# 32 transposes ahead of the first scores, the first weight chunk loaded earlier, and an addition moved from VectorE to ScalarE

## The chip, the core and the metric

The kernel runs on one core of a Trainium2 chip. The metric is the device time of one execution in microseconds (us), median of a few runs; less is better. A core has TensorE (PE in the profile; its weight loads are PEld), VectorE (DVE), ScalarE (ACT), GpSimd (POOL) and SyncE (SP, which here only starts DMA transfers). Each engine works through its own list of instructions in order; semaphores tie the lists together.

## The reference

Causal attention with a decay, followed by two feed-forward layers. All is float32.

```python
scores = scale * q @ k.T                    # 4 batches, 8 heads, 576 tokens, head size 64
cum = cumsum(log(clip(f, 1e-4, 1.0)))       # decay per head and token
scores = where(causal, -1e9, scores + cum[:, None] - cum[None, :])
attn = exp(scores - max(scores))
attn = attn / (sum(attn) + 1e-9)            # the sum that the change touches
x = attn @ v                                # then heads side by side: 2304 tokens x 512
h = x @ w_in;  g = max(h, 0) + alpha * min(h, 0);   x = g @ w_out      # d_ff = 2048
h = x @ w_in2; g = 0 if h <= -1, h if h >= 1, else (h + 1)**2 / 4;     y = g @ w_out2
```

## The kernel before

Products are done in a split form: each float32 operand is held as a rounded high part ("hi") and a remainder ("lo"), and three matmuls (hi times hi, hi times lo, lo times hi) are summed in PSUM. ScalarE makes the high parts (or, for the first layer's weights, a converting DMA started by GpSimd does), GpSimd and VectorE make the remainders.

The 32 (batch, head) pairs are each cut in two passes over the tokens, 64 passes in eight sets of eight heads (`ORDER`, `shape_of`). A pass n is a chain over four engines:

- "high", "low": split q and k (ScalarE, GpSimd); "score": matmuls into `ps_s` (TensorE), in two or three tiles
- "reduce": mask and row minimum of the negated scores (VectorE, L924); "exp": exponential with the row sum in `rsum` (ScalarE, L809)
- "rden": sum plus EPS and its reciprocal (VectorE, L929 and L931); "norm": scale the rows (GpSimd, L1097)
- "turn": transposes (TensorE, L670); "evacuate" and "pt_low": high part and remainder of the turned rows (ScalarE L815, VectorE L935)
- "value": matmuls with v (TensorE, L684 for the first set, L695 for the others); "fetch", "join": the result to SBUF (ScalarE L820, VectorE L943)

The first set (set 0, passes 0 to 7, 256 tokens each) has nothing of the feed-forward layer beside it, since that needs its result. From set 1 on, the blocks of layer 1 (`block_steps`: 16 hidden chunks and 4 outputs) are interleaved with the passes on every engine. `first_units` is the first piece of that layer; it follows set 0. Layer 2 follows with no attention beside it.

What order the steps stand in on each engine is set by numbers: each step has a due time (`WHEN`, and `SET0_EVERY`, `W1_AHEAD`, `X_LOAD` and the like), `layer1_steps` sorts all steps by it, and each engine takes its own steps from that one list. A due time is no wait: only the order comes from it.

Ahead of the list each engine has a few steps written out by hand. SyncE starts the loads of f, of q, k and v of the first heads, then (when VectorE has the decay sums, `s_cum_lo`) eight small transfers that copy the decay rows of heads 0 to 7 into place (L573), then the first weight chunk `w_raw` (L551) and the rest of q, k, v. TensorE does one transpose of the identity (L752) and then waits for pass 0. A weight chunk c is complete when VectorE has made its remainder ("w_low", L1003), which waits for both copies of that chunk.

Of the kernel before, what the change touches and what calls it, by code (L numbers as in the profile page):

```python
# [40 lines left out]
FMIN, EPS = 1e-4, 1e-9  # L41
# [82 lines left out]
def tiles(n):  # L124

    return sum(len(shape_of(k).tiles) for k in range(n))
# [23 lines left out]


W_SEMS = 8
W1_FIRST = 4
SPLIT_AT = (HALF - 1, HALF - 2)
X2_SPLIT = ("out", 0, 0)
# [45 lines left out]
def split_step(T, step):  # L201
# [3 lines left out]
    if T == NBLK + 1 - half and 0 <= at < HALF:  # L205
# [6 lines left out]

WHEN = [
    {
        "low": [-3.258], "score": [-2.332, -2.24], "reduce": [-1.498, -1.348], "exp": [-1.57, -1.37],
        "rden": [-1.226], "norm": [-1.066], "turn": [-0.663], "evacuate": [-0.183], "pt_low": [0.183],
        "v_low": [-1.272], "value": [0.113], "fetch": [0.553], "join": [0.843], "high": [-3.622], "v_high": [-1.48],
    },
    {
        "load_qk": [-3.693], "load_cum": [-2.91], "load_v": [-1.285], "high": [-2.223], "low": [-2.633],  # L220
# [27 lines left out]

PER_BLOCK = len(block_steps())
TABLE = (0, 1, 2, 2, 3, 4, 3, 4)  # L250
SET0_LAST = -1.719
SET0_EVERY = 2.494
FIRST = (3, -3.247, -3.334, -3.277, -3.277, -3.547, -3.277)
EVERY = (2.9, 3.7, 3.75, 3.75, 3.75, 3.75, 3.75)
SLOT = (2.7, 2.85, 2.849, 2.855, 2.849, 2.849, 2.849)
W1_BEFORE = 0.636
W1_LAG = 0.399
W1_AHEAD = 3.294
W1_HIGH_AHEAD = 4.269
W1_LATER = 0.327  # L260
W1_LATER_EVERY = 1.33
W1_LATER_LAG = 1.04
ACTIVATE = 0.905
G_HIGH = 1.693
G_LOW = 2.327
SUM = 0.799
X_LOAD = (5.42, 1.93)
X_HIGH = (4.693, 1.111)
X_LOW = (4.477, 0.213)
Y_STORE = 0.879  # L270


def pass_steps(n):
# [9 lines left out]
def layer1_steps():  # L283
# [19 lines left out]
    for c in range(FC):  # L303
        if c < W1_FIRST:
            time, lag = SET0_LAST - (H - (H * c + H // 2) / W1_FIRST + W1_BEFORE) * SET0_EVERY, W1_LAG * SET0_EVERY
# [7 lines left out]
def attention_feed_forward(nc, qk, v, f, w1, w2, alpha, out):  # L313
# [7 lines left out]
    with ExitStack() as ctx:  # L321
# [14 lines left out]
        ident = sb("ident", [P, P])  # L336
# [41 lines left out]
        rsum = sb("rsum", [P, 2, QT])  # L378
        rden = sb("rden", [P, 2, QT])
# [3 lines left out]
        ps_u = ctx.enter_context(nc.psum_tensor("ps_u", [P, 2, 512], F32))  # L383
# [20 lines left out]
        s_score, s_ttr, s_exp = sem("score_ready"), sem("score_reduced"), sem("exp_ready")  # L404
        s_den, s_rden, s_norm = sem("den_ready"), sem("rden_ready"), sem("prob_ready")
# [68 lines left out]
        def _(sp):  # L474
# [71 lines left out]
            def load_w1(c):  # L546
                if c >= W_SEMS:
                    w_low_wait(sp, c - W_SEMS)
                if c >= HOME:
                    sp.wait_ge(s_pv, groups(c - HOME + 1))  # L550
                sp.dma_start(w_raw[:, c, :], w1[c, :, :]).then_inc(s_w[c % W_SEMS], 16)  # L551

            def load_w2(c):

                sp.wait_ge(s_u, UNITS * NBLK + (HALF + KC if c < HALF else UNITS))
                if c >= W_SEMS:
                    sp.wait_ge(s_whi, c - W_SEMS + 1)
# [3 lines left out]
            def load_qk_first(g):  # L561
                n0, n1 = QK_GROUPS[g]
                sp.dma_start(first_raw[0:D, HOME + n0:HOME + n1, 2 * SPLIT_X:4 * SPLIT_X],
                             qk[n0:n1, 0:D, 0:2 * SPLIT_X].rearrange("h p s -> p h s")).then_inc(s_qk0[g], 16)

            def load_v_first(g):
                n0, n1 = V_GROUPS[g]
                kt = SPLIT_X // P
                sp.dma_start(w_raw[:, HOME + n0:HOME + n1, kt * D:2 * kt * D],
                             v[n0:n1, :, 0:kt, :].rearrange("h p k d -> p h (k d)")).then_inc(s_v0[g], 16)  # L570
# [6 lines left out]
            load_qk_first(0)  # L577
            load_v_first(0)
            load_qk_first(1)
            sp.wait_ge(s_cum_lo, 1)  # L580
            for n in range(H):
                rows_first(n)
            load_w1(0)
            load_qk_first(2)
            load_v_first(1)
            sp.dma_start(alpha_sb[:, :], alpha).then_inc(s_alpha, 16)

            for what in layer1_steps():
# [41 lines left out]
        def _(pe):  # L630
# [146 lines left out]
        def _(act):  # L777
            def attention_step(what):
                kind, n, i = what
                shape, buf = shape_of(n), n % 2  # L780
                qw = shape.q1 - shape.q0
                if kind == "high" and n < H:
                    act.wait_ge(s_qk0[group_of(QK_GROUPS, n)], 16)
                    nc.scalar.activation(qk_home(n)[0:D, 0:2 * SPLIT_X], first_raw[0:D, HOME + n, 2 * SPLIT_X:4 * SPLIT_X],
                                         ACT.Copy).then_inc(s_qkhi0, 1)
                if kind == "high" and n >= H:
                    act.wait_ge(s_qk_in[buf], 16 * ((n - H) // 2 + 1))
                    if n >= H + 2:
                        act.wait_ge(s_score, tiles(n - 1))
                    nc.scalar.activation(hi[:, buf, QW:QW + shape.kw], qk_raw[:, buf, qw:qw + shape.kw], ACT.Copy)  # L790
                    nc.scalar.activation(hi[0:D, buf, QW - qw:QW], qk_raw[0:D, buf, 0:qw], ACT.Copy).then_inc(s_qkhi, 1)  # L791
                    nc.scalar.activation(lo[D:2 * D, buf, QW - qw:QW], qk_raw[D:2 * D, buf, 0:qw], ACT.Copy).then_inc(s_qhi, 1)
                if kind == "v_high" and n < H:
                    act.wait_ge(s_v0[group_of(V_GROUPS, n)], 16)
                    half = SPLIT_X // P * D
                    nc.scalar.activation(v_home(n)[:, 0:half], w_raw[:, HOME + n, half:2 * half], ACT.Copy).then_inc(s_vhi0, 1)
                if kind == "v_high" and n >= H:
                    act.wait_ge(s_v_in, 16 * (n + 1 - H))
                    if n >= H + 2:
                        act.wait_ge(s_pv, groups(n - 1))  # L800
                    kt = (shape.kw + P - 1) // P
                    nc.scalar.activation(v_st[:, buf, 0:kt, 0:D], v_raw[:, 0:kt, :], ACT.Copy).then_inc(s_vhi, 1)
                if kind == "exp":
                    act.wait_ge(s_ttr, tiles(n) + i + 1)
                    if i == 0:
                        ge(act, s_norm, n - 1)
                    t, at = prob[:, buf, shape.off[i]:shape.off[i] + KEYS[shape.tiles[i]]], shape.tiles[i]

                    nc.scalar.activation(t, t, ACT.Exp, bias=nmax[:, buf, at:at + 1], scale=-1.0,  # L809
                                         accum_out=rsum[:, buf, at:at + 1]).then_inc(s_exp, 1)  # L810
                if kind == "evacuate":
                    G, (c0, c1) = groups(n) + i, span_of(shape, i)
                    act.wait_ge(s_tr, G + 1)
                    ge(act, s_pv, G - 1)
                    nc.scalar.activation(pt[:, G % 2, 0, c0:c1], ps_t[:, G % 2, c0:c1], ACT.Copy).then_inc(s_pthi, 1)  # L815
                if kind == "fetch":
                    act.wait_ge(s_pv, groups(n + 1))
                    if n < H:
                        rows = slice(D * (n % 2), D * (n % 2) + D)
                        nc.scalar.activation(x_hi[rows, n % H // 2, 0:qw], ps_o[0:D, buf, 0:qw], ACT.Copy).then_inc(s_ocopy, 1)  # L820
                        return
                    if n >= H + 2:
                        act.wait_ge(s_xst[(n - 2) % H], 16 * ((n - 2) // H))
                    else:
                        ge(act, s_join, n - 1)

                    nc.scalar.activation(x_head[:, buf, 0:qw], ps_o[D:2 * D, buf, 0:qw], ACT.Copy).then_inc(s_ocopy, 1)
# [77 lines left out]
        def _(dve):  # L905
            def attention_step(what):
                kind, n, i = what
                shape, buf = shape_of(n), n % 2
# [15 lines left out]
                    nc.vector.tensor_tensor_reduce(out=t, in0=sc, in1=mask, scale=-SCALE, scalar=3.0e38, op0=ALU.add, op1=ALU.min,  # L924
                                                   accum_out=nmax[:, buf, at:at + 1]).then_inc(s_ttr, 1)
                if kind == "rden":
                    dve.wait_ge(s_exp, tiles(n + 1))
                    i0, i1 = shape.tiles[0], shape.tiles[-1] + 1
                    nc.vector.tensor_scalar(rden[:, buf, i0:i1], rsum[:, buf, i0:i1], EPS, None, ALU.add).then_inc(s_den, 1)  # L929
                    dve.wait_ge(s_den, n + 1)  # L930
                    nc.vector.reciprocal(rden[:, buf, i0:i1], rden[:, buf, i0:i1]).then_inc(s_rden, 1)  # L931
                if kind == "pt_low":
                    G, (c0, c1) = groups(n) + i, span_of(shape, i)
                    dve.wait_ge(s_pthi, G + 1)
# [101 lines left out]
            for what in layer1_steps():  # L1036
# [3 lines left out]
                elif what[0] == "activate":  # L1040
                    T, half, i = what[1:]
# [174 lines left out]
```

## Time and profile before

| | us |
|---|---|
| median of three runs | 1032.13 (1030.61 to 1032.67) |
| profiled execution, whole time | 1031.82 |
| its span (first to last instruction) | 1030.0 |
| TensorE busy in the span | 1006.6 (98%) |
| VectorE, ScalarE, GpSimd busy | 567.1, 467.9, 555.6 |
| chain of waits: share of TensorE | 92% |

The share of busy time hides where the rest lies: from 100 us on TensorE is busy 927.03 of 930 us. Its idle time is almost all in the first tenth of the span, where the first set of passes runs alone.

### The profile page before, as it was taken

To read this page: it belongs to the slowest core of one execution; us is meant where nothing else is said; L and a number is where in the kernel's file an instruction comes from. 1 tells how busy PE (TensorE), PEld (TensorE's weight loads), DVE (VectorE), ACT (ScalarE), POOL (GpSimd) and SP (SyncE) were. 2 spreads that over 40 slices of the span, in tenths; PEclk is the share of its full clock that TensorE was granted. 3 is DMA by queue.
4 is the path that set the end of the run, shared out by engine and by line. 5 is a ranking of instruction groups with operands and counts; after the bars stand their busy time and mean duration, and the time that the engine had idled before them with its cause. 6 is when DMAs were issued, how large, how long until landed. Compare 5 with 4: busy or idle time off the path is not lost.

```text
span 1030.0 us, 17564 instructions
## 1 busy us (share of the span) xinstructions
PE 1006.6 (98%) x6289; PEld 924.7 (90%) x6289; DVE 567.1 (55%) x1454; ACT 467.9 (45%) x1086; POOL 555.6 (54%) x553
## 2 busy tenths in 40 slices
PE   5889999999999999999999999999999999999999
PEld 3779999999999999999999998888888888888898
DVE  7588666566565566566656456552433525243355
ACT  5546777666565565666654242431312214132222
POOL 6687877786675775777765545632414214231322
PEclk9999999999999999999999999999999999999999
DMA  7496422411332332322321244011001101100010
GB/s 221 142 314 204 142 68 73 130 56 40 92 96 53 99 92 72 106 77 53 119 70 37 72 164 186 1 37 45 1 1 41 41 0 41 41 0 0 20 42 21
DMA packets 43147, 80.09 MB, mean 78 GB/s; under 512 B 4480, under 2 KB 25024, under 8 KB 43072
## 3 DMA queue, kind: packets, MB, share of 16 engines
q1 hardware_dynamic: 40768, 70.73, 22.0%
q0 software_dynamic: 2304, 8.39, 2.5%
q8 instruction: 44, 0.72, 0.3%
q14 instruction: 31, 0.25, 0.1%
HBM read 65.31 MB, written 13.78 MB: 77 GB/s over the span
## 4 chain that ended last, share of the span: by engine, by line
PE 92%; DVE 4%; issue 1%; DMA 1%; ACT 1%; SPq 1%; POOL 0%; DVEq 0%; ACTq 0%
PE ps_u L715 28%; PE ps_u L729 28%; PE ps_s L729 10%; PE ps_s L715 10%; PE ps_t L670 5%; PE ps_o L695 3%; PE ps_s L657 3%; PE ps_s L655 2%; PE ps_o L691 1%; DVE w_lo L1003 1%; PE ps_o L684 1%; DMA qk_raw<-qk 1%; DVE rden L929 1%; DVE g_tmp L959 0%; DVE pt L935 0%
## 5 line engine op out<-in xcount | busy, mean ns | idle before, releaser
L1114 POOL TENSOR_TENSOR g_lo<-g_tmp,g_hi 128x288 fp32r<-128x288 f32 (+3 forms) x208 | 198.3, 959 | 326.5 <-ACT g_hi L844 326.5
L729 PE MATMUL ps_u<-g_hi,w_hi 128*128 128x288 f32 (+3 forms) x672 | 214.4, 319 | 0.8 <-DVE y_sum L984 0.4
L715 PE MATMUL ps_u<-x_hi,w_hi 128*128 128x288 f32 (+3 forms) x664 | 213.1, 321 | 1.1 <-DVE g_tmp L961 1.1
L729 PE MATMUL ps_u<-g_hi,w_lo 128*128 128x288 f32 (+3 forms) x672 | 210.7, 313 | 0.0
L729 PE MATMUL ps_u<-g_lo,w_hi 128*128 128x288 f32 (+3 forms) x672 | 210.6, 313 | 0.0
L715 PE MATMUL ps_u<-x_hi,w_lo 128*128 128x288 f32 (+3 forms) x664 | 209.0, 315 | 0.0
L715 PE MATMUL ps_u<-x_lo,w_hi 128*128 128x288 f32 (+3 forms) x664 | 208.9, 315 | 0.0
L849 ACT ACTIVATE g_tmp<-g_tmp,half_col 128x512 f32<-128x512 f32 (+1 forms) x80 | 54.6, 682 | 282.1 <-DVE g_tmp L970 282.1
L1097 POOL TENSOR_TENSOR prob<-prob,rden 128x512 f32<-128x512 f32 (+3 forms) x160 | 127.0, 819 | 86.2 <-DVE rden L931 86.1
L729 PEld LDWEIGHTS ps_u<-g_hi,w_hi 128*128 128x128 f32 x672 | 126.4, 188 | 7.5 <-DVE y_sum L986 0.7
L715 PEld LDWEIGHTS ps_u<-x_hi,w_hi 128*128 128x128 f32 x664 | 125.5, 189 | 8.2 <-DVE g_tmp L961 1.9
L729 PEld LDWEIGHTS ps_u<-g_lo,w_hi 128*128 128x128 f32 x672 | 126.5, 188 | 6.0
L729 PEld LDWEIGHTS ps_u<-g_hi,w_lo 128*128 128x128 f32 x672 | 126.3, 188 | 5.7
L715 PEld LDWEIGHTS ps_u<-x_lo,w_hi 128*128 128x128 f32 x664 | 125.6, 189 | 6.1
L844 ACT ACTIVATE g_hi<-g_tmp 128x288 fp32r<-128x288 f32 (+3 forms) x208 | 102.1, 492 | 62.9 <-DVE g_tmp L961 57.5
L715 PEld LDWEIGHTS ps_u<-x_hi,w_lo 128*128 128x128 f32 x664 | 125.4, 189 | 5.7
L1081 POOL TENSOR_TENSOR lo<-qk_raw,hi 64x768 fp32r<-64x768 f32 (+2 forms) x56 | 102.8, 1836 | 21.3 <-ACT hi L791 21.1
L809 ACT ACTIVATE prob<-prob,nmax 128x512 f32<-128x512 f32 (+3 forms) x160 | 96.0, 600 | 27.2 <-DVE nmax L924 26.1
L924 DVE CUSTOM_DVE_ANT_0 prob<-ps_s,causal 128x512 f32<-128x512 f32 (+3 forms) x160 | 83.8, 539 | 34.9 <-issue 34.6
L815 ACT ACTIVATE pt<-ps_t 128x384 fp32r<-128x384 f32 (+2 forms) x128 | 63.5, 501 | 78.7 <-PE ps_t L670 61.2
L959 DVE TENSOR_SCALAR g_tmp<-ps_u,alpha_sb 128x288 f32<-128x288 f32 (+2 forms) x128 | 66.0, 515 | 59.1 <-PE ps_u L715 54.4
L935 DVE TENSOR_TENSOR pt<-ps_t,pt 128x384 fp32r<-128x384 f32 (+2 forms) x128 | 71.3, 568 | 28.6 <-ACT pt L815 28.2
(94 smaller groups left out, 1783.4 us busy)
## 6 DMA issues: line engine op xcount, KB each, us to landing
w_raw<-w SPq DMA_DIRECT2D x32, 512.0 KB, 6.2
qk_raw<-qk SPq DMA_DIRECT2D x32, 384.0 KB, 3.3
w_hi<-w POOLq DMA_DIRECT2D x16, 512.0 KB, 5.5
qk_raw<-qk SPq DMA_DIRECT2D x16, 448.0 KB, 3.5
v_raw<-v SPq DMA_DIRECT2D x32, 160.0 KB, 2.3
y<-y_sum SPq DMA_DIRECT2D x4, 1024.0 KB, 4.4
x_raw<-y_scratch SPq DMA_DIRECT2D x4, 768.0 KB, 4.4
y_scratch<-y_sum SPq DMA_DIRECT2D x4, 576.0 KB, 3.6
```

The source lines that it names most:

```text
L715: last = nc.tensor.matmul(unit_bank(T, u), w[:, fc, P * k:P * k + P], x[:, k, 0:n], start=(k == 0 and x is xh and w is w_hi), stop=(k == K ...
L729: last = nc.tensor.matmul(unit_bank(T, u), w[:, fc, DM + P * m:DM + P * m + P], x[:, c, 0:n], start=(c == 0 and w is w_hi and x is gh), st ...
L809: nc.scalar.activation(t, t, ACT.Exp, bias=nmax[:, buf, at:at + 1], scale=-1.0, accum_out=rsum[:, buf, at:at + 1]).then_inc(s_exp, 1)
L815: nc.scalar.activation(pt[:, G % 2, 0, c0:c1], ps_t[:, G % 2, c0:c1], ACT.Copy).then_inc(s_pthi, 1)
L844: nc.scalar.activation(gh[:, fc % HALF, 0:w], gt[:, fc % RING, 0:w], ACT.Copy).then_inc(s_ghi, 1)
L849: nc.scalar.activation(t, t, ACT.Square, bias=half_col[:, 0:1], scale=0.5).then_inc(s_sq, 1)
L924: nc.vector.tensor_tensor_reduce(out=t, in0=sc, in1=mask, scale=-SCALE, scalar=3.0e38, op0=ALU.add, op1=ALU.min, accum_out=nmax[:, buf, at ...
L935: nc.vector.tensor_tensor(pt[:, G % 2, 1, c0:c1], ps_t[:, G % 2, c0:c1], pt[:, G % 2, 0, c0:c1].bitcast(F32), ALU.subtract).then_inc(s_ptl ...
L959: nc.vector.tensor_scalar(t, hid, 0.0, alpha_sb[:, fc:fc + 1], ALU.min, ALU.mult).then_inc(s_m, 1)
L1081: nc.gpsimd.tensor_tensor(lo[0:D, buf, QW - qw:QW + shape.kw], qk_raw[0:D, buf, 0:qw + shape.kw], hi[0:D, buf, QW - qw:QW + shape.kw].bitc ...
L1097: last = nc.gpsimd.tensor_tensor(t, t, rden[:, buf, at:at + 1].to_broadcast([P, KEYS[at]]), ALU.mult)
L1114: nc.gpsimd.tensor_tensor(gl[:, fc % HALF, 0:w], gt[:, fc % RING, 0:w], gh[:, fc % HALF, 0:w].bitcast(F32), ALU.subtract).then_inc(s_glo, 1)
```

## The change

Five things. TensorE does 32 more transposes of the identity into `ps_u` after the one it did already (`keep_busy`). SyncE starts the load of weight chunk 0 ahead of the wait for the decay sums, and starts the last q, k and v loads of set 0 after two of the eight small row transfers and not after all eight. ScalarE adds EPS to the row sums right after the last exponential of a pass, in place, and VectorE keeps only the reciprocal. And the numbers of the due times are set anew, which moves steps on ScalarE, VectorE, SyncE and GpSimd.

```diff
+BUSY_START = 32
@@ WHEN, first table (set 0); the other tables are unchanged
-        "low": [-3.258], "score": [-2.332, -2.24], "reduce": [-1.498, -1.348], "exp": [-1.57, -1.37],
+        "low": [-3.258], "score": [-2.036, -1.944], "reduce": [-1.528, -1.387], "exp": [-1.533, -1.333],
...
-SET0_EVERY = 2.494
+SET0_EVERY = 2.554
...
@@ SyncE
             load_qk_first(1)
+            load_w1(0)
             sp.wait_ge(s_cum_lo, 1)
             for n in range(H):
                 rows_first(n)
-            load_w1(0)
-            load_qk_first(2)
-            load_v_first(1)
+                if n == 1:
+                    load_qk_first(2)
+                    load_v_first(1)
@@ TensorE, after the transpose of L752
+                for k in range(count):
+                    nc.tensor.transpose(ps_u[:, k % 2, 0:P], ident[:, :], ident[:, :])
+            keep_busy(BUSY_START)
@@ ScalarE, step "exp"
+                    if i == len(shape.tiles) - 1:
+                        i0, i1 = shape.tiles[0], shape.tiles[-1] + 1
+                        act.wait_ge(s_exp, tiles(n + 1))
+                        nc.scalar.activation(rsum[:, buf, i0:i1], rsum[:, buf, i0:i1], ACT.Copy, bias=EPS).then_inc(s_den, 1)
@@ VectorE, step "rden"
-                    dve.wait_ge(s_exp, tiles(n + 1))
+                    dve.wait_ge(s_den, n + 1)
                     i0, i1 = shape.tiles[0], shape.tiles[-1] + 1
-                    nc.vector.tensor_scalar(rden[:, buf, i0:i1], rsum[:, buf, i0:i1], EPS, None, ALU.add).then_inc(s_den, 1)
-                    dve.wait_ge(s_den, n + 1)
-                    nc.vector.reciprocal(rden[:, buf, i0:i1], rden[:, buf, i0:i1]).then_inc(s_rden, 1)
+                    nc.vector.reciprocal(rden[:, buf, i0:i1], rsum[:, buf, i0:i1]).then_inc(s_rden, 1)
```

TensorE's list is the same as before but for the 32 transposes. On SyncE, the start of the list before:

```order
L563 DMA first_raw<-qk 64x3x512
L573 DMA w_hi<-cum_parts 2x1x256 x8
L551 DMA w_raw<-w 128x1024
L563 DMA first_raw<-qk 64x3x512
L569 DMA w_raw<-v 128x5x128
```

And after the change (`w_raw<-w` is weight chunk 0, `w_hi<-cum_parts` a decay row, `first_raw<-qk` q and k of three heads):

```order
L564 DMA first_raw<-qk 64x3x512
L552 DMA w_raw<-w 128x1024
L574 DMA w_hi<-cum_parts 2x1x256 x2
L564 DMA first_raw<-qk 64x3x512
L570 DMA w_raw<-v 128x5x128
L574 DMA w_hi<-cum_parts 2x1x256 x6
```

The weight chunk has moved ahead of the wait and of all eight rows; six rows have moved behind the q, k and v loads.

On ScalarE, the list before from the last exponentials of pass 1 to the end of pass 2's (`prob,rsum<-prob,nmax` is an exponential, `x_hi<-ps_o` the fetch of pass 0, `pt<-ps_t` an evacuation, `w_lo<-w_raw` a high part of v):

```order
L815 ACTIVATE pt<-ps_t 128x384
L784 ACTIVATE w_hi<-first_raw 64x512
L809 ACTIVATE prob,rsum<-prob,nmax 128x128
L796 ACTIVATE w_lo<-w_raw 128x128
L820 ACTIVATE x_hi<-ps_o 64x256
L809 ACTIVATE prob,rsum<-prob,nmax 128x256
L815 ACTIVATE pt<-ps_t 128x384
```

And after:

```order
L827 ACTIVATE pt<-ps_t 128x384
L792 ACTIVATE w_hi<-first_raw 64x512
L817 ACTIVATE prob,rsum<-prob,nmax 128x128
L817 ACTIVATE prob,rsum<-prob,nmax 128x256
L822 ACTIVATE rsum<-rsum 128x2
L832 ACTIVATE x_hi<-ps_o 64x256
L804 ACTIVATE w_lo<-w_raw 128x128
L827 ACTIVATE pt<-ps_t 128x384
```

The second exponential of a pass no longer stands behind the fetch of an earlier one, and the new addition stands behind it. The same holds for passes 2 to 7.

## Rows read from the trace of the kernel before

**Rows 1.** The page: span, TensorE's busy time, granted clock by slice, weight loads.

```profile
span 1030.0 us, 17564 instructions
...
PE 1006.6 (98%) x6289; PEld 924.7 (90%) x6289; DVE 567.1 (55%) x1454; ACT 467.9 (45%) x1086; POOL 555.6 (54%) x553
...
PEclk9999999999999999999999999999999999999999
...
w_raw<-w SPq DMA_DIRECT2D x32, 512.0 KB, 6.2
```

**Rows 2.** Stretches from:to; busy us (instructions) per engine, granted clock, DMA.

```profile
8.60:48.60 40.00, 33.36 (x125) 25.45 (x125) 27.40 (x94) 19.28 (x63) 27.42 (x39) 1.00 0.58 182
48.60:70.00 21.40, 17.22 (x117) 16.39 (x116) 16.77 (x39) 10.68 (x33) 15.15 (x21) 0.92 0.95 332
...
100.00:1030.00 930.00, 927.03 (x5819) 855.00 (x5817) 490.64 (x1238) 414.03 (x924) 487.33 (x455) 1.00 0.20 62
```

**Rows 3.** Timeline of TensorE: start, us, what, [idle before, releaser].

```profile
1.64 0.45 PE L752 MATMUL ps_o<-ident 128*128 128x128 f32 x1 [1.64 <-POOL ident L1133]
8.60 0.65 PE L648 MATMUL ps_s<-w_hi 64*128 64x128 f32 x2 [6.51 <-POOL w_hi L1076]
...
14.86 0.90 PE L670 MATMUL ps_t<-ident,prob 128*128 128x128 f32 x3 [1.37 <-POOL prob L1097]
...
18.76 1.19 PE L684 MATMUL ps_o<-pt,w_lo 128*64 128x256 f32 x6 [0.75 <-DVE pt L935]
```

**Rows 4.** Waits of TensorE, whole span: us in total, times, longest.

```profile
PE ps_o L684 <- DVE pt L935: 5.0, 6, 2.0
PE ps_o L695 <- DVE pt L935: 3.5, 2, 2.9
```

**Rows 5.** Timeline of TensorE in the first units of layer 1.

```profile
49.54 0.41 PE L745 MATMUL ps_u<-x_lo,w_hi 128*128 128x256 f32 x1
49.75 0.41 PE L745 MATMUL ps_u<-x_hi,w_lo 128*128 128x256 f32 x1
...
51.33 0.27 PE L745 MATMUL ps_u<-x_hi,w_lo 128*128 128x256 f32 x1
51.44 0.28 PE L745 MATMUL ps_u<-x_hi,w_hi 128*128 128x256 f32 x1
```

**Rows 6.** Stretches, as in rows 2: the clock falls and rises.

```profile
64.60:64.80 0.20, 0.20 (x3) 0.20 (x2) 0.20 (x1) 0.20 (x2) 0.00 (x0) 0.50 0.94 318
...
67.80:68.00 0.20, 0.20 (x3) 0.20 (x3) 0.20 (x1) 0.20 (x2) 0.20 (x1) 0.64 0.50 205
```

**Rows 7.** Timeline of ScalarE.

```profile
6.16 0.30 ACT L876 ACTIVATE warm<-half_col 128x1 f32<-128x1 f32 x2
...
11.48 0.29 ACT L796 ACTIVATE w_lo<-w_raw 128x128 fp32r<-128x128 f32 x1
...
20.27 0.50 ACT L809 ACTIVATE prob<-prob,nmax 128x256 f32<-128x256 f32 x1
```

**Rows 8.** Timeline of VectorE.

```profile
12.30 1.26 DVE L929 TENSOR_SCALAR rden<-rsum 128x2 f32<-128x2 f32 x1 [0.90 <-ACT prob L809]
...
14.96 1.43 DVE L1003 TENSOR_TENSOR w_lo<-w_raw,w_hi 128x1024 fp32r<-128x1024 f32 x1 [0.64 <-DMA w_raw<-w]
16.31 1.65 DVE L929 TENSOR_SCALAR rden<-rsum 128x2 f32<-128x2 f32 x1
...
58.84 1.41 DVE L929 TENSOR_SCALAR rden<-rsum 128x2 f32<-128x2 f32 x1 [0.67 <-ACT prob L809]
```

**Rows 9.** The addition L929 over the span: ns min/median/max.

```profile
L929 DVE TENSOR_SCALAR rden<-rsum x64: 156/169/1649, 12.3 to 553.5; 128x2 f32<-128x2 f32 x32, 128x3 f32<-128x3 f32 x32
```

**Rows 10.** Timeline of GpSimd around the addition of pass 0.

```profile
12.26 1.27 POOL L1076 TENSOR_TENSOR w_hi<-first_raw,w_hi 64x512 fp32r<-64x512 f32 x1
13.84 0.97 POOL L1097 TENSOR_TENSOR prob<-prob,rden 128x128 f32<-128x128 f32 x2 [0.31 <-DVE rden L931]
```

**Rows 11.** Timeline of SyncE's DMA queue: the eight row transfers.

```profile
5.98 5.02 SPq L573 DMA_DIRECT2D w_hi<-cum_parts  x8
```

More of the change, by code:

```diff
@@ L214 @@
     {
-        "low": [-3.258], "score": [-2.332, -2.24], "reduce": [-1.498, -1.348], "exp": [-1.57, -1.37],
-        "rden": [-1.226], "norm": [-1.066], "turn": [-0.663], "evacuate": [-0.183], "pt_low": [0.183],
-        "v_low": [-1.272], "value": [0.113], "fetch": [0.553], "join": [0.843], "high": [-3.622], "v_high": [-1.48],
+        "low": [-3.258], "score": [-2.036, -1.944], "reduce": [-1.528, -1.387], "exp": [-1.533, -1.333],
+        "rden": [-1.226], "norm": [-1.042], "turn": [-0.631], "evacuate": [0.166], "pt_low": [0.196],
+        "v_low": [-1.29], "value": [0.124], "fetch": [0.723], "join": [0.747], "high": [-3.654], "v_high": [-1.871],
     },
@@ L250 @@
 TABLE = (0, 1, 2, 2, 3, 4, 3, 4)
-SET0_LAST = -1.719
-SET0_EVERY = 2.494
+SET0_LAST = -1.648
+SET0_EVERY = 2.554
 FIRST = (3, -3.247, -3.334, -3.277, -3.277, -3.547, -3.277)
@@ L255 @@
 SLOT = (2.7, 2.85, 2.849, 2.855, 2.849, 2.849, 2.849)
[L256 to L259, printed above, removed]
+W1_BEFORE = 0.744
+W1_LAG = 0.376
+W1_AHEAD = 3.616
+W1_HIGH_AHEAD = 4.217
 W1_LATER = 0.327
-W1_LATER_EVERY = 1.33
-W1_LATER_LAG = 1.04
+W1_LATER_EVERY = 1.336
+W1_LATER_LAG = 1.086
 ACTIVATE = 0.905
 G_HIGH = 1.693
[L265 to L270, printed above, removed]
+G_LOW = 2.395
+SUM = 0.77
+X_LOAD = (5.773, 1.709)
+X_HIGH = (4.693, 1.339)
+X_LOW = (4.482, 0.21)
+Y_STORE = 0.946
 def pass_steps(n):
@@ L752, in _, with keep_busy @@
             nc.tensor.transpose(ps_o[:, 0, 0:P], ident[:, :], ident[:, :]).then_inc(s_u, UNITS)
+            def keep_busy(count):
+                for k in range(count):
+                    nc.tensor.transpose(ps_u[:, k % 2, 0:P], ident[:, :], ident[:, :])
+            keep_busy(BUSY_START)
             pe.wait_ge(s_const, 1)
```

## The prediction

> **What bounds the kernel now.** I read the page first, then stretches of the span, then the waits and the timeline of the stretch that stood out. The page shows TensorE busy for 1006.6 of 1030.0 us [rows 1], so 23.4 us of idle time is all that better ordering could win, beside time that TensorE works at a low clock. The stretches show where it lies: from 100 us on TensorE is busy 927.03 of 930 us, so nothing after 100 us can give more than 3 us; from 8.60 to 48.60, while set 0 runs alone, it is busy 33.36 of 40 us and idle 6.64; from 48.60 to 70 it is idle 4.2 [rows 2]. Ahead of 8.60 it has nothing to do.
>
> The waits name the causes. Six times TensorE waits for the remainder of the turned rows before a value step of set 0, 5.0 us in total [rows 4], and once 1.37 us for the scaled rows of pass 0 [rows 3]. After set 0 one wait of 2.9 us stands out (a value step of pass 8, L695).
>
> The third thing to see is the clock, and here the row of granted clock misleads. It reads 9 everywhere in the page [rows 1] and 1.00 from 8.60 to 48.60 [rows 2]. But at 49.5 us matmuls of one form start 0.21 us apart, and at 51.4 us 0.11 us apart [rows 5]. 256 columns in 0.21 us is 1.2 GHz, in 0.11 us 2.4 GHz. So all of set 0 ran at the low level, and the record starts only with a first change. It rose between 49.8 and 51.3 us, after the dense full-size matmuls of the first units had run since 48.6 us; it fell again by 64.6 us (0.50), after TensorE had stood idle 2.9 us, and was back by 68 us [rows 4, 6]. The 33.36 us of TensorE in set 0 would be about half of that at the high level.
>
> **The change part by part.**
>
> *The 32 transposes.* The three transposes of a pass take 0.90 us with their end, and start about 0.22 us apart at the low clock (0.90 us less the 0.45 us that the single one at 1.64 took, over two) [rows 3]. So 32 take 32 x 0.22 = 7.0 us. They follow the transpose that started at 1.64 us, so they end at about 8.9 us if the clock stays low. The first score started at 8.60 us, released by GpSimd [rows 3]; it comes 0.3 us later. If the clock rises among them they end before 8.6 us and cost nothing. They write `ps_u`, which nobody else uses before the first units.
>
> What they may bring is the clock. In this trace the clock did not rise in 40 us of set 0, in which TensorE was busy 83% of the time (33.36 of 40) with small scores, values with 64 columns, and transposes; it rose only under dense full matmuls [rows 2, 5]. The three transposes of a pass never stood alone, so no row says whether 32 of them in a row do it. And once up, it would have to stay up while TensorE does 16.7 us of work spread over some 30 us, more idle than busy; the one fall of the trace came after an idle gap of 2.9 us [rows 4, 6]. I take the clock as unchanged in set 0, with 0 us from it, and the other ends as rivals.
>
> The Trainium skill ("TensorE: Matmul & The Clock Gate", Part 4: PE-mode transpose) speaks against this edit: the full clock "doesn't engage for transpose-mode (it doesn't count as PE-busy the same way)". No run here shows it yet. By that rule the result is my forecast; with transposes that count like other matmuls it would be one of the two rivals below.
>
> *Weight chunk 0 sooner.* VectorE stood idle 0.64 us at 14.96 for this transfer, since SyncE had spent 5.0 us on eight row transfers before it [rows 8, 11]; that wait goes. What can it cost? The first two rows must land before the first score, and now 512 KB stand in front of them. Such a load lands 6.2 us after its issue [rows 1]; issued at 3.3 us (four issues at 0.63 us from 0.8 us on, by the 5.02 us of eight) [rows 11] it lands at 9.5 us, and if the rows must wait for all of it the first score comes 0.9 us late. Since they were issued at 6 us and were in place by 8.6 us, I take 0, with 0.9 as the bad end.
>
> *The addition on ScalarE.* On VectorE it takes 0.17 us at the median but up to 1.65 us [rows 9]. The long ones end with a GpSimd instruction: the one at 12.30 ends at 13.56, when GpSimd's L1076 ended at 13.53, and only then could GpSimd scale the rows, at 13.84 [rows 8, 10]. So this small instruction cannot start while GpSimd runs. The reciprocal never did that. In the stretch of set 0 the additions cost VectorE 1.26, 1.65 and six more; each delays the remainder that TensorE waits for. On ScalarE the nearest row is an instruction of one column, two in 0.30 us, so 0.2 us [rows 7]; the other end is an exponential, 0.50 us. I take 0.2 us, and 0.25 with the wait for its own exponential. It stands behind the exponential on which the chain depends anyhow, so a pass whose addition was unhindered (0.17) loses 0.1 us, one that was held gains up to 1.4 us.
>
> *The new order.* ScalarE had the second exponential of pass 2 behind the fetch of pass 0, which waits for TensorE's value step; it ran at 20.27, after that value step had ended at 19.95 [rows 3, 7]. Now it stands ahead. The high part of v of head 0, at 11.48 between two exponentials [rows 7], moves ahead too, which clears ScalarE by 0.2 us and lets GpSimd do L1076 earlier, so the rows of pass 0 are scaled at about 13.1 us and not 13.84. TensorE's own order is unchanged.
>
> *Sum for set 0.* TensorE's 33.36 us of work stay. Of its 6.64 us idle, these remain: 0.4 of the 1.37 before the first turn (its scores end at 13.8, the scaled rows come about 14.1 with the later first score), 1.2 of the longest wait of 2.0 (no scores stand between turn and value there, so the copy by ScalarE and the subtraction by VectorE are bare), 0.4 of the last, 0.3 between the first two scores, 0.3 for what I overlook. That is 2.6 us, so 4.0 go; less 0.3 for the late first score: 3.7 us.
>
> *Behind set 0.* The addition at 58.84 took 1.41 us [rows 8] with the remainder for pass 8 three steps behind it; at 0.2 us the wait of 2.9 us becomes 1.7. If that is short enough, the clock does not fall: about 3.3 us at half rate (64.6 to 67.9) [rows 6] cost 1.7 us. I count 1.2 and half of 1.7, together 2.0 us. In the saturated part from 100 us the 48 additions are hidden on both engines (ScalarE is busy 414 of 930 us), and I count 0.
>
> Total 5.7 us. The profiled execution took 1031.82 us (span 1030.0), so 1026.1; the median of the runs is 0.3 above it, so **1026.4 us**.
>
> **Rivals.**
>
> *The clock rises with the transposes and stays up through set 0.* TensorE then needs 16.7 us for set 0 and is no longer the bound. GpSimd is: it works 27.42 us in those 40 us, VectorE 27.40 with its held additions [rows 2]. With gaps I take 30 us, so 10 us less, 1 us more for the first units that ran at the low level until about 51 us, and 2.0 behind: 13 us, 1019 us. For it: continuous work raised the clock once. Against it: TensorE would be half idle.
>
> *It rises and falls back after the first passes.* Only the first two scores and a turn go at double rate, 1 us of their path, beside no late first score: 1025 us.
>
> *The gain is lost again.* The passes come earlier but the weights do not: between 48.6 and 70 us the DMA engines are busy 95% [rows 2], and twelve chunks still have to come. If the transfers end when they ended, 48.6 to 100 us stretches by what set 0 gave, and about 1.5 us are left: 1030.6 us. Against it: no step of VectorE waited for a weight chunk there, and the loads are issued when the passes free their buffers, so they move along.
>
> *Slower: the additions on ScalarE lengthen the path of the 48 later passes.* Each addition stands in front of a copy of turned rows for the value step of an earlier pass. If that copy is late by 0.25 us and TensorE has nothing else ready, 48 x 0.25 = 12 us are added: 1038 us. It decides from 0.12 us a pass (5.7 / 48). Against it: ScalarE is 55% idle there, and other blocks' matmuls stand between.
>
> **How the numbers follow.** Forecast 0.47; clock stays up 0.17; rises and falls 0.18; gain lost 0.11; slower 0.07. The likeliest case gives 1026.4 us. The range reaches down to 1018 to take in the high clock, and up to 1031 to take in the lost gain; the unknown costs (0.9 us for the rows, 0.5 for the addition) lie within it. A measurement tells 0.2%, about 2 us, from no change. Faster than that are the first three cases, less a part of the forecast's lower tail: 0.82 less 0.01, rounded to 0.82 with a little of the fourth; same 0.11; slower 0.07.
>
> **What would show it.** Right: transposes 0.22 us apart to about 8.9 us; scores of set 0 as long as before (0.65 us for the pair); the first turn near 14.1 to 14.4 us; no value step of set 0 but the seventh waiting over 0.7 us; first units near 45 us; reciprocals at 0.17 us without a long addition before them. Wrong: score pairs of half that length in set 0, a first score after 9.2 us, or TensorE idle for more than 2 us after 100 us more than before.

## The result: 2.6 us less, where 5.7 were forecast

| | before | after |
|---|---|---|
| median | 1032.12 us (20 runs, 1030.32 to 1033.02) | 1029.48 us (20 runs, 1027.51 to 1031.75) |
| ratio to before | | 0.9978 (95% interval 0.9972 to 0.9985) |
| profiled execution, its span | 1031.82, 1030.0 | 1027.51, 1025.3 |
| TensorE busy, mean granted clock | 1006.6 | 1010.6, 0.982 |

The change is faster, and the time lies in the forecast range. But the gain is less than half of what was forecast. The profiled execution of after happens to be the fastest of its 20, so its 4.7 us less of span must not be read as the result. A second profile of the same kernel (e1 below, span 1026.8) is nearer to the median, and I use it for the account behind set 0.

Part of the gain is lost outside the span. The whole time is longer than the span by 1.8 us in before (1031.82 and 1030.0) and by 2.2 in after (1027.51 and 1025.3). The median of that difference is 1.76 to 1.83 us in every kernel with the addition on VectorE (before, e4, e11) and 2.15 to 2.21 in every one with it on ScalarE. So the span itself is some 3.0 us shorter at the median (about 1030.3, and 1027.3), and the kernels with the moved addition lose 0.4 us outside it. No run shows why.

TensorE's timeline of after, up to the first value step (start us, us, engine line op, tiles, count, idle before and its releaser):

```profile
1.89 6.14 PE L758 MATMUL ps_u<-ident 128*128 128x128 f32 x32
10.14 0.44 PE L650 MATMUL ps_s<-w_hi 64*128 64x128 f32 x2 [2.11 <-DMA w_hi<-cum_parts]
...
12.83 0.66 PE L650 MATMUL ps_s<-w_hi 64*128 64x128 f32 x2 [0.60 <-DVE nmax L936]
...
15.24 0.90 PE L672 MATMUL ps_t<-ident,prob 128*128 128x128 f32 x3
...
45.40 0.52 PE L747 MATMUL ps_u<-x_hi,w_hi 128*128 128x256 f32 x1
```

Set 0 ends 3.2 us sooner: the first units start at 45.40 where they started at 48.58. The transposes end at 8.03, the first score comes at 10.14 and not at 8.60 [rows 3], released by the decay rows' transfer. That pair of score matmuls takes 0.44 us, the next 0.66. So the clock had risen, and it fell again. The row of granted clock says the same (windows of after: length, busy time and count of PE, PEld, DVE, ACT, POOL, then the clock, the DMA share and GB/s):

```profile
10.00:10.50 0.50, 0.36 (x2) 0.30 (x2) 0.50 (x1) 0.00 (x0) 0.50 (x2) 0.89 1.13 341
10.50:11.00 0.50, 0.50 (x3) 0.37 (x2) 0.50 (x1) 0.00 (x0) 0.50 (x2) 0.50 1.12 198
...
45.40:50.00 4.60, 4.60 (x30) 4.46 (x29) 0.97 (x3) 1.18 (x4) 2.49 (x5) 0.72 1.10 401
```

After 10.5 us the clock stays at 1.2 GHz until about 47.9 us, as it did until the first units in before [rows 5].

The surprise of set 0 stands on VectorE and GpSimd. After, first VectorE, then GpSimd:

```profile
8.71 3.75 DVE L1037 TENSOR_TENSOR cum_parts<-cum,cum_parts 32x320 fp32r<-32x320 f32 x1
12.40 0.27 DVE L936 CUSTOM_DVE_ANT_0 prob<-ps_s,causal 128x128 f32<-128x128 f32 x1
...
13.97 0.17 DVE L941 RECIPROCAL rden<-rsum 128x2 f32<-128x2 f32 x1 [0.94 <-ACT rsum L822]
...
9.20 1.28 POOL L1086 TENSOR_TENSOR w_hi<-first_raw,w_hi 64x512 fp32r<-64x512 f32 x1
10.42 0.46 POOL L1096 TENSOR_TENSOR w_lo<-w_raw,w_lo 128x128 fp32r<-128x128 f32 x1
10.84 1.27 POOL L1086 TENSOR_TENSOR w_hi<-first_raw,w_hi 64x512 fp32r<-64x512 f32 x1
14.22 0.97 POOL L1107 TENSOR_TENSOR prob<-prob,rden 128x128 f32<-128x128 f32 x2 [2.11 <-DVE rden L941]
```

And the same place in before:

```profile
8.71 2.12 DVE L1027 TENSOR_TENSOR cum_parts<-cum,cum_parts 32x320 fp32r<-32x320 f32 x1
10.76 0.27 DVE L924 CUSTOM_DVE_ANT_0 prob<-ps_s,causal 128x128 f32<-128x128 f32 x1
...
9.19 1.28 POOL L1076 TENSOR_TENSOR w_hi<-first_raw,w_hi 64x512 fp32r<-64x512 f32 x1
11.85 0.45 POOL L1086 TENSOR_TENSOR w_lo<-w_raw,w_lo 128x128 fp32r<-128x128 f32 x1 [1.38 <-ACT w_lo L796]
```

One instruction of VectorE, the low part of the decay sums, takes 3.75 us and not 2.12. In before GpSimd paused from 10.47 to 11.85 and VectorE finished in that pause; after, GpSimd runs on to 12.11. So the first reduction comes at 12.40 and not 10.76. In both the subtraction ends about 0.35 us after GpSimd's last instruction ahead of a pause (10.83 and 10.47, 12.46 and 12.11).

Behind set 0, every wait of TensorE over 0.3 us in after, until 80 us:

```profile
50.61 0.38 PE L717 MATMUL ps_u<-x_hi,w_hi 128*128 128x256 f32 x1 [0.53 <-DVE g_tmp L971]
52.60 0.39 PE L717 MATMUL ps_u<-x_hi,w_hi 128*128 128x256 f32 x1 [0.31 <-DVE g_tmp L971]
55.08 0.33 PE L657 MATMUL ps_s<-hi,lo 128*128 128x128 f32 x1 [0.47 <-POOL lo L1091]
58.78 0.65 PE L697 MATMUL ps_o<-pt,v_st 128*128 128x256 f32 x4 [1.55 <-DVE pt L945]
63.77 0.30 PE L657 MATMUL ps_s<-hi,lo 128*128 128x128 f32 x1 [1.12 <-DMA lo<-cum_scratch]
66.35 0.68 PE L697 MATMUL ps_o<-pt,v_st 128*128 128x256 f32 x4 [0.45 <-POOL v_st L1101]
74.28 0.65 PE L697 MATMUL ps_o<-pt,v_st 128*128 128x256 f32 x4 [0.50 <-DVE pt L945]
75.66 0.38 PE L731 MATMUL ps_u<-g_hi,w_hi 128*128 128x256 f32 x1 [0.73 <-DVE y_sum L994]
```

The wait of 2.9 us [rows 4] became 1.55, as forecast to 0.15 us, and the clock did not fall. But waits of 1.12 (decay rows of pass 11), 0.45 (v of pass 9), 0.50 and 0.73 us follow it, 2.8 us together, where in before 0.63 and 0.43 us follow the 2.9. The first three stand in before too.

### The profile page after: what moved, and what is told of

Its sections match the earlier page's. It is cut to its first block, busy times and chain, and to the rows that moved or that the text cites. A ratio compares the mean times of both kernels' runs of the same rounds, so it can differ in the third digit from the quotient of the medians.

```text
span 1025.3 us, 17628 instructions
## 1 busy us (share of the span) xinstructions
PE 1010.6 (99%) x6321; PEld 928.7 (91%) x6321; DVE 555.1 (54%) x1390; ACT 480.5 (47%) x1150; POOL 554.7 (54%) x553
## 4 chain that ended last, share of the span: by engine, by line
PE 93%; DVE 4%; issue 2%; ACT 1%; POOL 0%; DVEq 0%
PE ps_u L731 29%; PE ps_u L717 29%; PE ps_s L731 10%; PE ps_s L717 10%; PE ps_t L672 5%; PE ps_o L697 3%; PE ps_s L659 3%; PE ps_s L657 3%; DVE w_lo L1013 2%; PE ps_o L693 1%; PE ps_o L686 1%; ACT prob L817 0%; DVE g_tmp L969 0%; PE ps_s L650 0%; PE ps_u L747 0%
```

## The experiments

All are timed in five rounds, with before on the same chip (its medians are 1031.85 to 1032.16, so kernels timed on different chips are compared by their ratios). "Lead" is how much sooner TensorE reaches the same step than in before.

**The same kernel again.** No edit.

> The changed kernel unchanged, for a second profiled execution: its first was the fastest of 20 (1027.51 us against a median of 1029.48). Theory A (the weight chunk in front of the decay rows holds the first score back, and the rest of set 0 goes as forecast): first score again near 10.1 us, first units near 45.4 us, median 1029.5 us; the spread of up to 4 us arises behind 48 us, in the waits of TensorE there. Theory B (the gain of set 0 is lost where the DMA engines are busy): the same median, but with TensorE idle for 2 us more between 48 and 100 us than the 5.7 us of the first profile.

1029.30 us, ratio 0.9981 (0.9971 to 0.9991): the result stands. Its profile shows the first score at 9.37, not 10.14, and still the second at 12.81, which waits for VectorE's reduction, and first units at 45.37. When the decay rows land varies, but it does not matter for the end of set 0 (first units at 45.40 and 45.37).

Turns of e1 that pair with turns of before at 57.19, 65.65, 73.82, 80.81 and 92.40 us (passes 8 to 11 and 13), with the wait between the last two:

```profile
54.10 0.49 PE L672 MATMUL ps_t<-ident,prob 128*128 128x128 f32 x3
...
60.72 0.49 PE L672 MATMUL ps_t<-ident,prob 128*128 128x128 f32 x3
...
85.64 0.33 PE L657 MATMUL ps_s<-hi,lo 128*128 128x128 f32 x1 [1.02 <-POOL lo L1091]
...
89.51 0.49 PE L672 MATMUL ps_t<-ident,prob 128*128 128x128 f32 x3
```

With 69.03 and 77.16 for passes 10 and 11 the lead is 3.1, 4.9, 4.8, 3.65 and 2.9 us. It is 2.7 at the next turn, and a turn at 559.70 in before comes at 556.97, 2.7 us sooner. So set 0 gave 3.2, the shorter wait and a part of the clock 1.7 more, and 2.2 us were lost between 61 and 96 us. From there to the turn at 557 nothing changes; the span ends 3.2 us sooner. The fastest execution, the profile of after, differs here: it has no wait at 85.6 us, pass 13 turns at 88.51, a lead of 3.9, and the lead at the turn near 556 us is 4.2.

**No transposes.** The changed kernel, its 32 extra transposes gone.

```diff
-BUSY_START = 32
+BUSY_START = 0
```

> The changed kernel without the 32 transposes. In its profile the clock rose among them, at about 7 us, and fell back at 10.4 us, with only the first two score matmuls in between. Theory A: they give nothing, since the clock is high while TensorE waits for the decay rows; the first pair of scores takes 0.65 us in place of 0.44; time 0.2 us more than the changed kernel, so 1029.7 us. Theory B says the same. If the high clock had a longer effect, the time is 1 us or more longer.

1028.79 us, ratio 0.9968 (0.9958 to 0.9979). First score at 9.86 with a pair of 0.66 us (low clock), second at 12.82, first units at 45.40. The transposes bring nothing, though they do raise the clock. By the ratios e2 is even 1.0 us below after, but the intervals overlap, so a cost of the transposes is not shown.

**Decay rows ahead of weight chunk 0.**

```diff
             load_qk_first(1)
-            load_w1(0)
...
                 if n == 1:
+                    load_w1(0)
                     load_qk_first(2)
```

> The changed kernel with the load of weight chunk 0 put behind the first two decay rows (still ahead of the other six). Theory A: the rows land by 8.6 us as in the kernel before, the first score starts at 8.6 us instead of 10.1, with the clock still high for the first scores; set 0 ends 1.5 us earlier or more, and the time is 1027.5 us, 2 us less than the changed kernel. Theory B: set 0 ends earlier and the median stays at 1029.5 us, since the weights come when they came.

1029.93 us, ratio 0.9983 (0.9973 to 0.9993). TensorE in e3:

```profile
8.60 0.41 PE L650 MATMUL ps_s<-w_hi 64*128 64x128 f32 x2 [1.53 <-POOL w_hi L1086]
...
12.80 0.66 PE L650 MATMUL ps_s<-w_hi 64*128 64x128 f32 x2 [2.81 <-DVE nmax L936]
```

So the chunk in front of the rows does delay the first score by 0.8 to 1.5 us (9.37 and 10.14 against 8.60), and that delay costs nothing: the second score waits for VectorE until 12.8 either way, and the first units come at 45.59, no sooner than in after. Both theories had set 0 end earlier, and both missed there.

**The addition back on VectorE**, everything else changed.

```diff
@@ ScalarE, step "exp"
...
-                        nc.scalar.activation(rsum[:, buf, i0:i1], rsum[:, buf, i0:i1], ACT.Copy, bias=EPS).then_inc(s_den, 1)
@@ VectorE, step "rden"
...
+                    nc.vector.tensor_scalar(rden[:, buf, i0:i1], rsum[:, buf, i0:i1], EPS, None, ALU.add).then_inc(s_den, 1)
...
```

> The changed kernel with the addition of EPS back on VectorE, all else as changed (order, transposes, loads). Theory A: the addition is held by GpSimd's instructions again, up to 1.6 us at a time, in set 0 and at the wait of 2.9 us behind it; time 1031 us, 1.5 us more than the changed kernel. Theory B: set 0 is longer but the time is within 0.5 us of the changed kernel.

1032.49 us, ratio 1.0005 (0.9996 to 1.0014): the whole gain is gone. VectorE and then TensorE of e4:

```profile
56.86 1.69 DVE L937 TENSOR_SCALAR rden<-rsum 128x2 f32<-128x2 f32 x1 [0.67 <-ACT prob L817]
...
59.52 2.26 DVE L1011 TENSOR_TENSOR w_lo<-w_raw,w_hi 128x1024 fp32r<-128x1024 f32 x1
...
62.40 1.08 PE L697 MATMUL ps_o<-pt,v_st 128*128 128x256 f32 x4 [4.08 <-DVE pt L943]
```

First units come at 46.73, but the value step of pass 8 then waits 4.08 us.

**Only the addition moved**, all else as before (the two edits of e4 the other way round, on the kernel before).

> The kernel before with one part of the change alone: the addition of EPS on ScalarE. Theory C (set 0 is held by VectorE instructions that GpSimd does not let start, and so is the stretch behind it; the added instruction on ScalarE is what frees them): set 0 ends 1 to 1.5 us earlier than in the kernel before (48.58 us), the wait of 2.9 us behind it falls to about 1.6 us, and the time is 2 to 3 us less than the kernel before: nearly all of the gain of the whole change (2.8 us). Theory D (the new order gives the gain): less than 1 us.

1029.45 us against 1031.85, ratio 0.9975 (0.9966 to 0.9984). This one edit gives the whole gain, as far as the intervals tell. First units at 46.51, and at pass 8:

```profile
58.07 0.17 DVE L933 RECIPROCAL rden<-rsum 128x2 f32<-128x2 f32 x1 [0.90 <-ACT rsum L814]
...
59.01 1.22 DVE L1005 TENSOR_TENSOR w_lo<-w_raw,w_hi 128x1024 fp32r<-128x1024 f32 x1
...
60.84 0.65 PE L695 MATMUL ps_o<-pt,v_st 128*128 128x256 f32 x4 [1.54 <-DVE pt L937]
```

After reaches the first units 1.1 us sooner than e5, and its median is the same.

**GpSimd pauses for VectorE.** No transposes, and one wait more on GpSimd, ahead of the low part of v of head 0:

```diff
+                    if n == 0:
+                        pool.wait_ge(s_cum_lo, 2)
```

> The changed kernel without the transposes, and with GpSimd waiting for VectorE's second decay part ahead of its first remainder of v. In all kernels with the new order that VectorE instruction took 3.7 us from 8.7 us on (2.1 us in the kernel before), until GpSimd paused at 12.1 us, and the second pass's scores came at 12.8 us whenever the first's had come. Theory C: it ends at about 10.8 us, the second scores come at 11.5 us or earlier, set 0 ends 1 us earlier or more than at 45.4, and the time is 1 us less than without transposes (1028.8 us), unless the stretch behind set 0 takes it back. Theory D (the DMA transfers bound the start): second scores still after 12.5 us.

1028.27 us, ratio 0.9965 (0.9951 to 0.9979). VectorE and TensorE of e6:

```profile
8.71 2.11 DVE L1037 TENSOR_TENSOR cum_parts<-cum,cum_parts 32x320 fp32r<-32x320 f32 x1
...
11.93 0.69 PE L650 MATMUL ps_s<-w_hi 64*128 64x128 f32 x2
...
14.64 0.90 PE L672 MATMUL ps_t<-ident,prob 128*128 128x128 f32 x3 [0.40 <-DMA w_hi<-cum_parts]
```

A pause of 0.43 us on GpSimd brings VectorE's instruction back from 3.75 to 2.11 us. The first turn comes 0.6 us sooner, the first units at 44.79. Against e2 (1028.79) the intervals overlap, so the step is shown and its worth at the end is not.

**TensorE kept busy through set 0.** The order of e3, and 116 further transposes: 24 behind the scores of pass 0, 12 behind those of pass 1, ten behind each of the eight turns of set 0.

```diff
+                    if what[1:] == (0, 1):
+                        keep_busy(24)
+                    if what[1:] == (1, 1):
+                        keep_busy(12)
...
+                    if what[1] < H:
+                        keep_busy(10)
```

> The changed kernel with weight chunk 0 behind the first two decay rows, and with further transposes of the identity in TensorE's gaps of set 0: 24 after the first scores, 12 after the second, 10 after the turned rows of each pass. It asks whether the clock can be held high through set 0 and what that is worth. Theory C: the clock stays high to the first units (matmul pairs of 0.44 us all through set 0), TensorE is not the bound then, and set 0 ends at 38 to 42 us in place of 45.4; time 1024 to 1027 us. Theory E (transposes in gaps do not hold it, it falls at the first wait): they cost 0.22 us each at the low clock, 10 in each of 8 passes, set 0 ends 10 to 17 us later, time 1040 us or more.

1026.45 us, ratio 0.9953 (0.9940 to 0.9967): by the ratios 3.1 us less than e3 and 2.6 less than after, with intervals apart. Against e2, which has no transposes at all, it is 1.5 us less, and there the intervals overlap. TensorE of e7, in the first passes and at the first units:

```profile
14.08 1.47 PE L758 MATMUL ps_u<-ident 128*128 128x128 f32 x12
15.39 0.49 PE L672 MATMUL ps_t<-ident,prob 128*128 128x128 f32 x3
15.72 1.26 PE L758 MATMUL ps_u<-ident 128*128 128x128 f32 x10
16.90 0.43 PE L650 MATMUL ps_s<-w_hi 64*128 64x128 f32 x2
...
43.40 0.34 PE L747 MATMUL ps_u<-x_hi,w_hi 128*128 128x256 f32 x1
43.57 0.28 PE L747 MATMUL ps_u<-x_lo,w_hi 128*128 128x256 f32 x1
43.69 0.28 PE L747 MATMUL ps_u<-x_hi,w_lo 128*128 128x256 f32 x1
```

Turns take 0.49 and not 0.90 us, score pairs 0.41 to 0.44, and the first units run 0.12 us apart from the second on, as they do in after only from 48.0 us: the clock is at 2.4 GHz all through set 0. Set 0 ends 2.0 us sooner than in after, short of the 38 to 42 us expected, and the stretch to the turn of pass 8 takes 7.59 us and not 8.72.

**Old due times.** The changed code with the numbers of before and no transposes.

```diff
-SET0_LAST = -1.648
-SET0_EVERY = 2.554
+SET0_LAST = -1.719
+SET0_EVERY = 2.494
...
```

> The changed kernel without the transposes and with the due times of the kernel before: only the addition on ScalarE and the order of the first loads are changed. Against the kernel without transposes (1028.8 us) it gives the worth of the new due times, against the one with only the addition moved that of the loads. Theory C: VectorE's second decay part takes 2.1 us as before, the first turn comes at 14 us; the held fetch and exponential order costs 1 to 2 us in set 0; time 1029.5 us. Theory D: the new order is the gain, and this comes out within 1 us of the kernel before.

1028.12 us, ratio 0.9965 (0.9953 to 0.9978), not above e2. VectorE's instruction takes 2.11 us, the second score comes at 11.53, and first units at 45.47. So no gain from the new numbers is shown.

**Weight chunks 4 to 7 sooner**, on the changed kernel (e9) and on the one before (e11). Both copies of these chunks stand earlier in the order:

```diff
+        sooner = 10.0 if W1_FIRST <= c < W_SEMS else 0.0
-        steps += [(time + lag, ("w_low", c)), (time - W1_HIGH_AHEAD, ("load_high", c))]
-        steps += [(time - W1_AHEAD, ("load_w1", c))] if c > 0 else []
+        steps += [(time + lag, ("w_low", c)), (time - W1_HIGH_AHEAD - sooner, ("load_high", c))]
+        steps += [(time - W1_AHEAD - sooner, ("load_w1", c))] if c > 0 else []
```

> The changed kernel with both copies of weight chunks 4 to 7 started some 20 us sooner, in set 0, where the DMA engines stand idle from 30 to 45 us. Theory F (behind set 0 TensorE's idle time is set by the transfers: from 45 to 80 us the DMA engines are busy 98%, and new waits for the decay rows of the next passes have come up): the idle time of TensorE between the first units and 100 us falls from 5.7 to 7.1 us (the three profiles of this order) to under 5, time 1027.5 us, 2 us less than the changed kernel. Theory G (it is set by VectorE, which works through its list with GpSimd holding it up): the waits move, the sum stays within 1 us, time 1029 to 1030 us.

> The kernel before with chunks 4 to 7 started sooner and nothing else. Theory F: 1 to 2 us less than the kernel before (its idle time behind set 0 is 5.6 us and 1.7 us lost to the clock). Theory G: within 0.7 us of it, since its longest wait there, 2.9 us, is VectorE held by GpSimd.

e9 took 1029.39 us (0.9981, 0.9972 to 0.9990), e11 1032.54 (1.0007, 0.9997 to 1.0017): no change in either. In e9 the DMA share from 45 to 60 us fell to 0.43 (0.99 in after), yet the waits behind set 0 stayed: 1.54 for the turned rows, 1.29 for the decay rows. So the transfers of chunks 4 to 7 are not what takes the gain. For the later ones this is not tried: from 60 to 75 us the DMA share of e9 is still 0.96.

**All together.** e7 with the pause of e6 and the early chunks of e9.

> The kernel with TensorE's gaps filled (1026.45 us), with GpSimd waiting for the second decay part, and with chunks 4 to 7 started sooner. Theory F: the three gains add up: 1 us at the start, 2 us behind set 0: 1023.5 us. Theory G: only that at the start comes, 1025.5 us.

1027.07 us, ratio 0.9956 (0.9943 to 0.9970), not below e7 and above what either theory gave. The parts do not add up; first units came at about 44.6 us, 1.2 later than in e7.

**Decay rows ahead of v, behind set 0.** In the trace of after SyncE started these (start us, us, engine line op):

```profile
44.86 0.34 SPq L498 DMA_DIRECT2D lo<-cum_scratch  x1
...
58.51 0.33 SPq L490 DMA_DIRECT2D v_raw<-v  x1
...
59.43 0.28 SPq L498 DMA_DIRECT2D lo<-cum_scratch  x1
```

The rows that TensorE waits for at 63.77 stand behind a load of v that cannot start until GpSimd's L1101 has ended at 58.49. The edit moves them ahead for passes 11 to 15, on the changed kernel (e12) and on e7 (e13):

```diff
+    sooner = {"load_cum": 1.5 if s == 1 and h >= 3 else 0.0}
-    return [(time + at * slot, (kind, n, i)) for ...]
+    return [(time + at * slot - sooner.get(kind, 0.0), (kind, n, i)) for ...]
```

> The changed kernel with one thing moved on SyncE: for passes 11 to 15 the transfer of the decay rows stands ahead of the v load of the pass two earlier, behind which it stood. In the trace of the changed kernel SyncE issued nothing from 46.7 to 58.51 us: it waited to load v of pass 9 until GpSimd had finished the remainder of v of pass 8 (58.49). The rows of pass 11 went out at 59.43 and TensorE waited 1.12 us for them at 63.77. Theory H (the order on SyncE makes this wait): the rows go out near 50 us, the wait at 63.8 goes, and the time is about 1.0 us lower, 1028.4 us. Rival I (TensorE is late there by GpSimd anyway, which runs without pause from 53.7 to 68 us): the wait goes, but the one on v_st at 66.4 us grows from 0.45 to about 1.5, and the time stays at 1029.4 us. Rival J (the transfer itself is slow between other transfers): the wait stays near 1.1 us even with rows issued 9 us sooner.

> The version with extra transposes that keep TensorE's clock high through set 0 (1026.45 us), with the same move of the row transfers for passes 11 to 15. Its waits for decay rows behind set 0 are 2.7 us in three, the longest 1.14. Theory H: at least the two for passes 11 and later go, and the time is 1 to 2 us lower, 1025 us. Rival I: the waits move to v_st and to the remainders of q and k (GpSimd), and the time stays at 1026.4 us.

TensorE of e12:

```profile
62.84 0.33 PE L658 MATMUL ps_s<-hi,lo 128*128 128x128 f32 x1 [0.32 <-POOL lo L1092]
...
66.22 0.68 PE L698 MATMUL ps_o<-pt,v_st 128*128 128x256 f32 x4 [1.22 <-POOL v_st L1102]
```

Rows issued at 49.96 end that wait, and the next one grows: 1.12 + 0.45 = 1.57 us in after, 0.32 + 1.22 = 1.54 in e12, now both for GpSimd. This is the mechanism of rival I. The time, 1028.18 us (0.9971, 0.9961 to 0.9980), is nearer to theory H, but its interval does not part it from after. In e13 the same two waits are 0.32 and 1.22 us, where e7 had 1.14 and 0.41. e13 has 1026.00 (0.9950, 0.9936 to 0.9963), the lowest median of all and not to be told from e7 either.

## Why the prediction missed

**The step that failed is the last term of the sum, "Behind set 0": it was to give 2.0 us.** In e1 it gave -0.5 (a lead of 3.2 us at the first units and 2.7 from 96 us on), in the fastest execution 1.0 (3.2 and 4.2). In the round of e1 the span at the median went from 1030.4 to 1027.15 us, which is what set 0 gave and nothing more. Its mechanism was right: without the addition at 58.84 the wait of 2.9 us became 1.55, and the clock did not fall. The clock was worth 1.3 us and not 1.7: between the turns of passes 8 and 10 TensorE was busy 12.64 us in before and 11.36 in e1. With 1.35 for the wait and 1.3 for the clock the lead should have gone from 3.2 to 5.9 us; it was 4.8 at the turn of pass 10, and 2.7 in the end. What the sum left out is who is late next. GpSimd hardly pauses there (windows of after from 55.4 to 75.4 us, columns as above):

```profile
55.40:65.40 10.00, 7.33 (x61) 6.98 (x60) 9.20 (x21) 6.08 (x20) 9.94 (x13) 1.00 0.89 292
65.40:75.40 10.00, 8.59 (x68) 7.90 (x66) 9.03 (x17) 5.16 (x16) 9.50 (x13) 1.00 1.00 332
```

9.94 and 9.50 of 10 us on GpSimd, and VectorE 9.20 and 9.03. TensorE's lead was then handed back in waits of 0.4 to 1.1 us. Behind the last two groups of them stand these rows of e1, of VectorE, ScalarE and GpSimd:

```profile
66.75 3.75 DVE L1013 TENSOR_TENSOR w_lo<-w_raw,w_hi 128x1024 fp32r<-128x1024 f32 x1
...
82.84 0.42 ACT L798 ACTIVATE hi<-qk_raw 128x256 fp32r<-128x256 f32 x1 [3.91 <-DMA qk_raw<-qk]
...
83.64 1.95 POOL L1091 TENSOR_TENSOR lo<-qk_raw,hi 64x512 fp32r<-64x512 f32 x1 [3.23 <-ACT hi L799]
```

- *61 to 69 us:* waits for the decay rows and for v of pass 9. e12 and e13 show for this pair that the wait which goes comes back on v_st, where GpSimd is late.
- *69 to 77 us:* the remainder of a weight chunk on VectorE takes 3.75 us, where the shortest of the 24 takes 1.21, while GpSimd works without a pause. The reductions of pass 11, the turned rows of pass 10 and the sums of a block stand behind it, and TensorE waits 0.71 us for the rows and 0.73 for the sums. So VectorE held by GpSimd, which the edit removed at one place, costs again at the next. This is read from the rows and not tried.
- *At 85.64 us:* the wait of 1.02 us is for GpSimd by name, but GpSimd stood idle 3.23 us before that instruction, for ScalarE, and ScalarE 3.91 us for a load of q and k that was started at 75.33. In the profile of after the same load was read at 81.63 and there is no such wait; in that of e6 it was read at 84.27 and the wait is 1.92 us. So this one follows the landing of a transfer.

My rival "the gain is lost again" had the right place and a price 1.1 us off the other way (1030.6 against 1029.5). It blamed the weight transfers. e9 and e11 rule out chunks 4 to 7 alone; the late load of q and k shows that transfers have a part. The prediction had looked only at VectorE's waits for chunks, and never asked how busy GpSimd was from 55 to 75 us. It also took the time outside the span as unchanged, and that grew by 0.4 us.

**The sum for set 0, 3.7 us, was 0.5 too high** (3.2 measured). By its parts:
- *The transposes* were to end at 8.9 us at a low clock and leave the clock alone. They ended at 8.03, since the clock rose near 7 us, and delayed no score. The clock fell back by 10.5 us, after TensorE had stood idle 2.1 us. This was the rival "rises and falls back", right as a mechanism; its 1 us did not come, because VectorE and not TensorE sets the second score (e2).
- *Weight chunk 0 sooner* was priced at 0 with 0.9 as the bad end. The first score came 0.8 to 1.5 us late, up to and beyond the bad end, and the price was still 0 (e3).
- *The new order* was to "let GpSimd do L1076 earlier", so that the rows of pass 0 would be scaled at 13.1. They were scaled at 14.22. The instruction did come earlier (10.84 for 12.26), and that took from VectorE the pause in which it finished its decay part: 1.6 us, which e6 and e8 bring back. The first turn was at 15.24, outside the 14.1 to 14.4 given.
- *The addition on ScalarE*: 0.20 us as estimated, and none of the 64 reciprocals over 0.18 us. e4 and e5 show that it is the whole gain. The rival "slower", 48 additions on the path, did not occur: in e1 the lead stays 2.7 us from 96 us to the turn at 557, and the span is 3.2 us shorter.

**What stays open.** Why after and e5 have one median although set 0 ends 1.1 us sooner in after: the work of GpSimd and the transfers behind set 0 both fit, but no run takes them away. Open too are the cause of the 0.4 us outside the span, and how much of the spread of 4 us between executions comes from when the load of q and k lands.

## What to carry to other kernels

A tiny instruction of VectorE that sits on a chain and can be held by GpSimd is worth moving to ScalarE even where it looks free at its median: read the longest of a group, not the mean. When a wait is removed, look at the busy time of *every* engine, and at the transfers, in the following 20 us before counting the gain: here GpSimd was busy 9.5 to 9.9 of 10 us, and the lead was handed back. And filler work that raises a clock must reach across the idle gaps too: 32 transposes ahead of the work gave nothing, 116 more spread over set 0 gave 3.1 us against e3.

## What the runs showed of the hardware

- *Transposes count for TensorE's clock.* 32 transposes of the identity raised it from 1.2 to 2.4 GHz (score pair 0.44 us with them, 0.66 without), and 24 and 12 behind the first two scores with ten behind each turn held it through set 0 (e7). The Trainium skill ("TensorE: Matmul & The Clock Gate", Part 4: PE-mode transpose) says that the full clock does not engage for them; the prediction leaned on that, and here the measurement decides against it.
- *Some instructions of VectorE end only when GpSimd pauses.* The same 32x320 subtraction took 2.12 us when GpSimd paused at 10.47, 2.11 in e6 with a pause of 0.43 us there, and 3.75 when GpSimd ran on to 12.11. The addition of 128x2 took 0.17 or up to 1.69, the remainder of a weight chunk 1.21 or up to 3.77. The reciprocal of 128x2 was never held. The Trainium skill ("SBUF — State Buffer", SBUF: two separate sides) describes a port pair that one of the two engines locks for a whole instruction when VectorE has two inputs in SBUF, and that the first to start gets it. The subtraction agrees in being blocked; but its record starts at 8.71, before GpSimd's of 9.20, and it ended only behind three instructions of GpSimd in a row, so who goes first is not as simple here.
- *Small transfers behind a large one on one queue land late.* Two decay rows, issued at 5.99 us behind a chunk of 512 KB issued at 3.33, released the first score at 9.37 to 10.14 us; without the chunk ahead it was GpSimd that released it, at 8.60.
